# The last matrix product of an expert and feed-forward chain, from seven block products with its output turned

### What does this kernel compute?

```python
attn_out = _attn_ref(q, k, v)                      # decayed linear attention, (4, 8, 768, 64)
x = attn_out.transpose(0, 2, 1, 3).reshape(B * S, H * D)          # (3072, 512)
# one of 8 experts for each token
out = np.zeros((N, D), dtype=np.float32)
for e in range(E):
    mask = e_idx == e
    h = np.maximum(x[mask] @ w1[e], 0.0)           # w1[e] 512 x 1024
    out[mask] = gate_w[mask, None] * (h @ w2[e])   # w2[e] 1024 x 512
# feed-forward for all tokens
h = out @ w_in                                     # 512 x 2048
g = h * (1.0 / (1.0 + np.exp(-1.702 * h)))
return g @ w_out                                   # 2048 x 512
```

### What does the change do?

The down-projection takes seven block products too. A block is 512 tokens by 1024 hidden channels, and 1024 hidden channels by 256 outputs. A group has 7 x 8 = 56 steps of one product and 128 hidden channels, each with 6 matmuls: 336 in a group instead of 384. In each, 128 hidden channels by 128 outputs of the weights are now stationary and 512 tokens move, so the output comes out turned, channels on partitions, and TensorE turns it back: 32 turns of 128 x 128 in a group.

The four sums of activation blocks are made by 8 DMAs each that add into `act_f` in place (`accum_op`), issued by GpSimd, with 8 plain copies to `act_kept` in DRAM and 8 within the core's memory: 48 DMAs of 256 KB in a group. So that only additions are needed, two of the four activation blocks are written negative (`gated`), and the weights of one product are negated as they are split. The sums of weight blocks for `w_out` are made by GpSimd in the expert phase, 8 more rounds of `mix_quads` beside the 8 for `w_in`. Partial products are kept by ScalarE (`keep_block`) and subtracted by VectorE (`add_block`); both copy turned output (`place_out`). The mixed inputs of the next group (`mix_x`, 4 in a group) move from VectorE to GpSimd for the groups after the first. The last half's stores wait for the last product, whose outputs are turned after the last matmul of the group, or, between groups, after the first product of the next one.

```diff
-NEXT_X = {2: (P1, 0), 4: (P5, 1), 6: (P6, 1), 7: (P3, 3), 9: (P7, 0), 10: (P2, 2), 12: (P4, 1)}
-NEXT_MIX = {3: (1, 1, 1, 0), 5: (2, 1, 3, 1), 8: (3, 0, 1, 0), 11: (4, 1, 2, 1)}
+NEXT_X = {4: (P1, 0), 9: (P5, 1), 14: (P6, 1), 18: (P3, 3), 23: (P7, 0), 28: (P2, 2), 33: (P4, 1)}
+KEEP_AT = {10: P1, 18: P5, 26: P6, 42: P7}
+ADD_AT = {34: P3, 43: P7, 50: P2}
+TURN_AT = {37: 0, 45: 1, 53: 2}
+PLACE_AT = {41: 0, 49: 1}
...
+            def sum_acts(g):
...
+                add = lambda dst, src: pool.dma_start(dst, src, accum_op=ALU.add)
...
+                def save(kk):
+                    pool.wait_ge(act_done, 4 * (PAIRS_F * g + kk) + 1)
+                    if g > 0:
+                        pool.wait_ge(act_summed[kk], summed_count(g - 1, P4))
+                    pool.dma_start(act_kept[kk], a(0, kk, 1)).then_inc(act_saved[kk % 2], DMA_INC)
...
+                def sum_p6(kk):
+                    pool.wait_ge(act_split, STEPS * g + PAIRS_F * P5 + kk + 1)
+                    pool.wait_ge(act_done, 4 * (PAIRS_F * g + kk) + 3)
+                    pool.wait_ge(act_summed[kk], summed_count(g, P5))
+                    add(a(0, kk, 1), a(1, kk, 1)).then_inc(act_summed[kk], DMA_INC)
+
+                def move(kk):
+                    pool.wait_ge(act_split, STEPS * g + PAIRS_F * P1 + kk + 1)
+                    pool.wait_ge(act_summed[kk], summed_count(g, P6))
+                    pool.dma_start(a(0, kk, 0), a(1, kk, 1)).then_inc(act_moved[kk % 2], DMA_INC)
+
+                def sum_p7(kk):
+                    pool.wait_ge(act_moved[kk % 2], turn_of(kk))
+                    pool.wait_ge(act_split, STEPS * g + PAIRS_F * P6 + kk + 1)
+                    add(a(0, kk, 0), act_kept[kk]).then_inc(act_summed[kk], DMA_INC)
...
+                for kk in range(PAIRS_F):
+                    sum_p6(kk)
+                    if kk == SPP:
+                        mix_x(1, P5, 1, 3, 1)
...
-                copy(act_hi[:, m % ACT_BUFS, :], act_f[:, f, p * HALF:(p + 1) * HALF]).then_inc(act_hi_done, 1)
+                if n in SUMMED:
+                    act.wait_ge(act_summed[kk], summed_count(g, n))
+                copy(act_hi[:, m % ACT_BUFS, :], act_operand(m)).then_inc(act_hi_done, 1)
...
+                if nth in (1, 4):
+                    nc.vector.scalar_tensor_tensor(here, src, -1.0, here, ALU.mult, ALU.mult).then_inc(act_done, 1)
+                else:
+                    tt(here, src, here, ALU.mult).then_inc(act_done, 1)
...
+            def turn_out(g, r):
+
+                for m in range(2):
+                    if r < 3:
+                        pe.wait_ge(down_added, 6 * g + 2 * r + m + 1)
+                    else:
+                        pe.wait_ge(last_kept[m], g + 1)
...
+                    for i in range(HT):
+                        last = turn(ps_turned[m][:, i, :], block[:, i * P:(i + 1) * P], identity)
+                    last.then_inc(out_turned, 1)
...
-                    last = split_products(ps_out[j][:, :], a(act_hi), a(act_lo), w(hi), w(lo), f == 0, f == FFC - 1)
...
+                for m in range(2):
...
+                    last = split_products(down_bank[product][m][:, :], hi[:, col:col + P], lo[:, col:col + P],
+                                          act_hi[:, step % ACT_BUFS, :], act_lo[:, step % ACT_BUFS, :],
+                                          kk == 0 and product in (P1, P5, P2, P4), kk == PAIRS_F - 1, skip=True)
```

More of the change, by code:

```diff
@@ L114, in out_count, with summed_count, kept_count, added_count @@
     return SPLITS * g + 2 * PAIRS_F + i + 1
+def summed_count(g, product):
+    return DMA_INC * (SUMS * g + SUMMED[product])
+def kept_count(g, product, m):
+    return 8 * g + 2 * (P1, P5, P6, P7).index(product) + m + 1
+def added_count(g, product, m):
+    return 6 * g + 2 * (P3, P7, P2).index(product) + m + 1
 IN_BUFS = 5
@@ L482, in piece_used, with out_block, block_done, out_place @@
             else:
-                eng.wait_ge(act_used, 2 * FFC * g + FPP * (k - PAIRS_F) + FPP)
+                eng.wait_ge(act_used, STEPS * g + SPP * (k - PAIRS_F) + SPP)
+        def out_block(product, m):
+            return {P3: h_sum[:, m, :], P4: h_sum[:, m, :], P7: (h_sum[:, 2, :], y_out[:, 0:HALF])[m],
+                    P2: kept_rows[:, m, :]}[product]
+        def block_done(eng, g, n, m):
+            if m == 0:
+                eng.wait_ge(down_done, PRODUCTS * g + n + 1)
+            else:
+                eng.wait_ge(act_used, STEPS * g + PAIRS_F * n + PAIRS_F)
+        def out_place(r, m):
+            side, half = PLACE_OF[PLACED[r]]
+            col = (2 * half + m) * P
+            return f_out[:, side * HT:(side + 1) * HT, col:col + P]
+        def act_operand(m):
+            n, kk = divmod(m, PAIRS_F)
+            late, side = OPERAND[n]
+            return act_f[:, kk + PAIRS_F * late, side * HALF:(side + 1) * HALF]
         def steering(eng, col, low, high):
@@ L777, in mix_quads, with sum_p5, sum_p4, mix_x @@
                 pool.dma_start(dst, mix_in[:, buf, :]).then_inc(quads_stored[buf], DMA_INC)
+            def sum_acts(g):
+                a = lambda late, kk, side: act_f[:, kk + PAIRS_F * late, side * HALF:(side + 1) * HALF]
+                q = lambda i: xT4[:, i]
+                sub = lambda dst, x, y: nc.gpsimd.tensor_tensor(dst, x, y, ALU.subtract)
+                add = lambda dst, src: pool.dma_start(dst, src, accum_op=ALU.add)
+                turn_of = lambda kk: DMA_INC * (PAIRS_F // 2 * g + kk // 2 + 1)
+                def save(kk):
[3 more added lines that the diff above has]
+                    pool.dma_start(act_kept[kk], a(0, kk, 1)).then_inc(act_saved[kk % 2], DMA_INC)
+                def sum_p5(kk):
+                    pool.wait_ge(act_done, 4 * (PAIRS_F * g + kk) + 2)
+                    pool.wait_ge(act_saved[kk % 2], turn_of(kk))
+                    add(a(0, kk, 1), a(0, kk, 0)).then_inc(act_summed[kk], DMA_INC)
+                def sum_p6(kk):
[11 more added lines that the diff above has]
+                    add(a(0, kk, 0), act_kept[kk]).then_inc(act_summed[kk], DMA_INC)
+                def sum_p4(kk):
+                    pool.wait_ge(act_split, STEPS * g + PAIRS_F * P7 + kk + 1)
+                    pool.wait_ge(act_done, 4 * (PAIRS_F * g + kk) + 4)
+                    pool.wait_ge(act_summed[kk], summed_count(g, P7))
+                    add(a(0, kk, 1), a(1, kk, 0)).then_inc(act_summed[kk], DMA_INC)
+                def mix_x(n, split, dst, x, y):
+                    if g + 1 == GROUPS:
+                        return
+                    if n == 0:
+                        pool.wait_ge(fT_copied, GT * (g + 2))
+                    else:
+                        pool.wait_ge(x_split, PRODUCTS * (g + 1) + split + 1)
+                        pool.wait_ge(x_mixed, 4 * (g + 1) + n)
+                    sub(q(dst), q(x), q(y)).then_inc(x_mixed, 1)
+                for kk in range(PAIRS_F):
+                    save(kk)
+                    if kk > 0:
+                        sum_p5(kk - 1)
+                sum_p5(PAIRS_F - 1)
+                mix_x(0, None, 1, 1, 0)
+                for kk in range(PAIRS_F):
+                    sum_p6(kk)
+                    if kk == SPP:
+                        mix_x(1, P5, 1, 3, 1)
+                mix_x(2, P1, 0, 1, 0)
+                move(0)
+                for kk in range(PAIRS_F):
+                    if kk + 1 < PAIRS_F:
+                        move(kk + 1)
+                    sum_p7(kk)
+                    if kk == SPP:
+                        mix_x(3, P6, 1, 2, 1)
+                for kk in range(PAIRS_F):
+                    sum_p4(kk)
@@ L808, in _ @@
                     pool_step(it * XG_BUFS + (FIRST_LOOPED + j), (FIRST_LOOPED + j) % XG_BUFS)
+                    if j < MIX_BUFS:
+                        hold(quads_stored[j], DMA_INC * (HEAD_LOOPS * per_buf + 1))
+                        load_quads(done_rounds + MIX_BUFS + j, j)
             fetch_first(range(FIRST_BUFS, GT))
+            for buf in range(MIX_BUFS):
+                mix_quads(done_rounds + MIX_BUFS + buf, buf, HEAD_LOOPS * per_buf + 2)
             with pool.Fori(READY_LOOPS, TILE_LOOPS) as it:
@@ L986, in out_hi @@
                 piece_used(act, piece - HI_BUFS)
-                copy(w_hi[piece % HI_BUFS][:, 0:PIECE], comb_f[piece % COMB_BUFS][:, 0:PIECE]).then_inc(w_hi_done, 1)
+                sign = -1.0 if i * SPP // PAIRS_F == NEGATED else 1.0
+                nc.scalar.activation(w_hi[piece % HI_BUFS][:, 0:PIECE], comb_f[piece % COMB_BUFS][:, 0:PIECE], ACT.Copy,
+                                     scale=sign).then_inc(w_hi_done, 1)
             def sums(g, k, product):
@@ L1019, in split_act, with keep_block, place_out @@
                     act.wait_ge(act_done, 4 * PAIRS_F * (g + 1))
-                copy(act_hi[:, m % ACT_BUFS, :], act_f[:, f, p * HALF:(p + 1) * HALF]).then_inc(act_hi_done, 1)
-            def take_out(g, p, i):
-                act.wait_ge(out_done, (2 * g + p) * (HT - 1) + i + 1)
```

(104 more changed lines are left out.)

142 lines of the change are left out of this document (76 added, 66 removed).

### Where does the old version spend its time?

The page is one execution under the profiler, slowest core; times in us unless marked ns, Lnnn a source line. Parts: engine busy times, 40 slices in busy tenths (PEclk is TensorE's granted clock), DMA queues, the critical chain, the costliest instruction groups (busy, mean ns, idle before and its releaser), DMA issues.

```text
span 963.8 us, 16746 instructions
## 1 busy us (share of the span) xinstructions
PE 946.2 (98%) x5941; PEld 776.0 (81%) x5942; DVE 485.7 (50%) x759; ACT 410.1 (43%) x657; POOL 247.9 (26%) x279
## 2 busy tenths in 40 slices
PE   7999999999999999999999999999999999999997
PEld 5878877888888888887788888888888888888886
DVE  2487684222222222234756875456687545766453
ACT  1435522222222222233666654356665435564442
POOL 3435426655334765200220001032000200000001
PEclk7999999999999999999999999999999999999999
DMA  7788496656335656211442334464123445222342
GB/s 256 244 288 315 188 196 190 238 197 210 118 125 171 202 193 249 65 47 68 161 157 66 88 89 152 142 208 131 68 86 90 152 142 164 89 87 88 100 133 74
DMA packets 51721, 145.19 MB, mean 151 GB/s; under 512 B 6204, under 2 KB 6372, under 8 KB 47540
## 3 DMA queue, kind: packets, MB, share of 16 engines
q1 hardware_dynamic: 30160, 85.50, 27.8%
q0 software_dynamic: 11504, 40.74, 12.8%
q10 hardware_dynamic: 9972, 17.89, 5.3%
HBM read 100.81 MB, written 34.90 MB: 141 GB/s over the span
## 4 chain that ended last, share of the span: by engine, by line
PE 94%; DMA 2%; issue 1%; DVE 1%; ACT 1%; POOL 0%; SPq 0%; POOLq 0%; ACTq 0%; DVEq 0%
PE bank L1738 27%; PE bank L1740 26%; PE bank L1739 26%; PE bank L1622 2%; PE bank L1777 2%; PE bank L1648 2%; DMA qk_in<-qk 2%; PE bank L1657 1%; PE bank L1600 1%; PE bank L1638 1%; PE bank L1609 1%; PE bank L1863 1%; PE bank L1668 1%; PE bank L1682 1%; PE bank L1689 0%
## 5 line engine op out<-in xcount | busy, mean ns | idle before, releaser
L1740 PE MATMUL bank<-w_hi,act_lo 128*128 128x512 f32 x384 | 150.3, 391 | 0.0
L1738 PE MATMUL bank<-w_hi,act_hi 128*128 128x512 f32 x384 | 150.1, 391 | 0.0
L1739 PE MATMUL bank<-comb_lo,act_hi 128*128 128x512 f32 x384 | 150.0, 391 | 0.0
L1738 PE MATMUL bank<-mix_hi,w_hi 128*128 128x512 f32 x336 | 131.8, 392 | 1.8 <-ACT h_sum L835 0.8
L1740 PE MATMUL bank<-mix_hi,comb_lo 128*128 128x512 f32 x336 | 131.6, 392 | 0.0
L1739 PE MATMUL bank<-mix_lo,w_hi 128*128 128x512 f32 x336 | 131.0, 390 | 0.0
L835 ACT ACTIVATE w_hi<-comb 128x1024 fp32r<-128x1024 f32 x96 | 96.0, 1002 | 75.9 <-PE bank L1740 73.2
L784 POOL DMA_INDIRECT out<-f_out,token_idx x24 | 26.1, 1088 | 385.7 <-ACT f_out L835 303.0
L1497 DVE TENSOR_TENSOR comb_lo<-comb,w_hi 128x1024 fp32r<-128x1024 f32 x48 | 58.7, 1224 | 72.5 <-ACT w_hi L835 71.8
L1162 DVE TENSOR_TENSOR hT_lo<-bank,hT_hi 128x512 fp32r<-128x512 f32 x52 | 35.8, 691 | 117.8 <-ACT hT_hi L835 117.8
L1503 DVE TENSOR_TENSOR h_sum<-bank,h_sum 128x512 f32<-128x512 f32 x72 | 49.5, 689 | 78.9 <-PE bank L1740 78.7
(11 more groups left out here) (238 smaller groups left out, 1642.1 us busy)
## 6 DMA issues: line engine op xcount, KB each, us to landing
comb<-w_comb SPq DMA_DIRECT2D x24, 1024.0 KB, 5.1
comb<-w_out SPq DMA_DIRECT2D x48, 512.0 KB, 3.6
qk_in<-qk SPq DMA_DIRECT2D x24, 512.0 KB, 5.0
raw<-w SPq DMA_DIRECT2D x24, 512.0 KB, 6.3
weights<-raw POOLq DMA_DIRECT2D x16, 512.0 KB, 4.1
w_comb<-mix_in POOLq DMA_DIRECT2D x8, 1024.0 KB, 4.3
y_slots<-y_out ACTq DMA_DIRECT2D x26, 256.5 KB, 4.3
v_in<-v SPq DMA_DIRECT2D x24, 256.0 KB, 5.6
```

Source lines behind the costliest of these rows:

```text
L1738: mm(dst, hi, w_hi, start=first, stop=False, skip_group_check=skip)
L1739: mm(dst, hi, w_lo, start=False, stop=False, skip_group_check=skip)
L1740: return mm(dst, lo, w_hi, start=False, stop=last, skip_group_check=skip)
```

### How fast was the old version?

| | before |
|---|---|
| time, median of 3 (lowest, highest) | 966.37 us (964.51, 967.23) |
| profiled execution: time, span | 965.33 us, 963.8 us |
| PE busy | 946.2 us, 98% |
| DVE busy | 485.7 us, 50% |
| ACT busy | 410.1 us, 43% |
| POOL busy | 247.9 us, 26% |
| mean granted TensorE clock | 0.994 |
| DMA | 145.19 MB, mean 151 GB/s |

### What happened to the run time?

Change in run time: +6.6%.

The changed kernel took 1029.57 us, median of four (1026.64 to 1032.45), against 966.52 us (964.51 to 967.23), the kernel before, with one more execution than above: a ratio of 1.0656, interval 1.0619 to 1.0692. It is 6.6% slower, far outside the predicted range of 948 to 976 us. The profiled execution has a span of 1030.9 us, 67.1 us more than before.

What follows compares the result with a forecast made beforehand. The prediction took TensorE to bound the down-projection before the change: -33 us of matmuls, +10 of turns and +6 of end gave -17 us, plus an estimated 12 us of waits. It forecast 961 us, range 948 to 976.

Steps and rivals of the forecast that it cites:

- TensorE bounds the stage, and each matmul taken out is worth 0.23 us: Down-projection: TensorE's operands are always ready and matmuls start every 0.23 us, so starts removed and waits made decide the time.
- 33 us off, 10 us of turns and 6 us of end: Down-projection: 144 matmuls removed save 33 us, 96 added turns cost 10 us, a longer end about 6 us.
- The sum without waits: Whole kernel: matmuls removed, turns added and longer end give -33 + 10 + 6 = -17 us, before any TensorE waits.
- Stops of TensorE of 3 to 6 us a group, 12 us in all: Down-projection: bursts of piece, input split and subtraction together make TensorE wait 3 to 6 us a group, 12 in all.
- nearly full, 73 us of work in 77 us: Down-projection: VectorE has 46 us of short and 27 us of long operations in a group of 77 us.
- The adding transfers have ten or more steps of time: Activation sums: adding DMAs mostly have ten or more steps; tightest is the copy then sum for the seventh product.
- The strongest way to the other side, 980 us: Down-projection: VectorE or the DMA chain behind GpSimd's waits sets the pace, 10 us or more a group; slower given 0.25.

### Why was the prediction wrong?

The kernel was forecast at 961 us and took 1029.57 us. The main cause: with seven products a step feeds TensorE for 1.4 us instead of 2.8 us, and three buffers of split activations keep two steps in hand, so that delays of its operands which it did not feel before now stop it. In the three down-projections it stood still or ran slowly for 63 us, against 33 us of matmuls saved. A second cause costs 18 us: the rounds in which GpSimd sums the blocks of w_out finish late. Four edits together took most of both away: the rounds left out, the sums of activations cut to 16 of 512 columns, the next group's mixed inputs subtracted by VectorE, and the hi part of each weight piece in a buffer of its own. With them the kernel, which then leaves out most of the sums, took 966.22 us.

**TensorE bounds the stage, and each matmul taken out is worth 0.23 us.** The first half held before the change only. The matmuls do still start 0.23 us apart in the changed down-projection where nothing stops them. But they were not the bound any more: TensorE's busy share fell from 98% to 92%.

**33 us off, 10 us of turns and 6 us of end.** Eight turns made the gap between two matmuls in the down-projection 0.8 us longer, as forecast. The end grew by 7.8 us, a little more than the 6 forecast, and eight of the turns stand in both terms, which is 0.8 us counted twice. With all four edits the three down-projections had about 17 us of stops left. Then -33 + 10 + 8 + 17 is 2 us, and timed beside the kernel before that kernel took 1.0019 times as long (1.0007 to 1.0032), 2 us more. The sum without waits was sound.

**Stops of TensorE of 3 to 6 us a group, 12 us in all: this is the step that failed.** They were 24, 22 and 18 us. VectorE was named as nearly full, 73 us of work in 77 us, and its bursts as what makes TensorE wait. The work was counted a little high: VectorE is busy for 73 us of a down-projection only when it also makes the four mixed inputs, 5 us, that the forecast left to GpSimd. And it was not what cost the time: when those four subtractions of 1.22 us were given back to it in each of two groups, the first down-projection became 5.4 us and the second 1.7 us shorter. Such bursts can still stand in the 17 us that all four edits left. Three other things starve the chain that makes TensorE's operands (ScalarE rounds, VectorE subtracts, here called a split):

- *Weight pieces land late.* A piece of 512 KB serves four steps, so one is needed every 5.5 us. With the sums' transfers beside them they land in 5.2 us median and up to 9.5 us, and ScalarE waits for them for 18.4 us. With the sums cut to 16 of 512 columns, the same transfers with the same waits, they land in 3.5 us and ScalarE never waits. That alone gave 15 us. With the other two causes taken away first, down-projections of 94.3, 92.5 and 90.9 us were left; with the sums cut as well (and the rounds for w_out, which lie ahead of this stretch, left out) they were 86.0, 86.0 and 82.9 us, 23 us less. The 94.3, 92.5 and 90.9 us are from that kernel's fastest execution, 9 us under its median; by the median times the step is about 30 us. The other two gave 7 us or less alone, so this is the largest single one, worth 15 to 30 us by what else is taken away.
- *GpSimd's subtractions hold VectorE.* A split of 0.69 us lasts 2.9 to 3.7 us while GpSimd subtracts a mixed input of the next group, eight times out of eight; with the subtractions on VectorE the longest was 0.77 us. The Trainium skill, page "SBUF — State Buffer", section "SBUF: two separate sides", says that a VectorE operation with two SBUF inputs and a GpSimd operation that reads SBUF shut each other out of a shared port pair for a whole instruction; by that, the trace agrees: a split reads two SBUF tensors, and it ended 0.56 us behind the subtraction each time. The other way round it was seen as well: with the sums on 16 columns, a GpSimd subtraction of 2.7 us with a VectorE subtraction of 1.22 us inside it took 3.5 us.
- *The hi buffer is free too late.* The hi part of a weight piece is written where that of the piece before the last lay. That makes a stop of 0.3 us, near the end of a group of 0.9 us, before most fourth steps. With a buffer of its own for each piece these stops went, but the time fell by only 6 us, as the next late piece was then waited for in full, 6.2 us once.

They cover for each other: of the 301 us of the three down-projections the edits against them took 15, 7 and 4 us one at a time, 26 in sum, and 46 us together, with the rounds for w_out left out as well. The edits against the last two took 23 us together while the sums were made in full, and 31 us once these were cut and the rounds left out. The single figures of 7 and 4 us are of the size of the spread: without the rounds for w_out, which end before this stretch, it was 5.6 us shorter too. The third group shows it without the held splits, as GpSimd subtracts nothing there: it took 97.0 us as changed, 89.7 with the sums cut, 96.6 and 90.9 in two kernels with a hi buffer for each piece, and 82.9 with both.

**The adding transfers have ten or more steps of time.** Right, as far as ScalarE's waits show it, and beside the point. It hardly ever waited for a sum (0.9 us once, in one of the runs). The forecast asked when the sums would be ready and not what their traffic would do to the transfers beside them.

**The strongest way to the other side, 980 us.** It named VectorE, or the chain of sums queued behind GpSimd's waits, as the pace. The side was right, but the pace was set by neither, and the size was 50 us short.

**What was not in it at all: the eight rounds for w_out.** The forecast put them at nothing, without a reason. The last is stored at about 432 us, ScalarE waits 20.8 us for it, as its next output takes the same memory, and TensorE stands idle for 15.4 us. Without them the time was 1011.33 us, 18 us less. In two profiles without them the up-projection began at 452.8 and 453.7 us, in five with them at 470.7 to 474.8 us.

What stays open: the most of some 17 us of stops with all four edits, of which 1.5 us stand at the second and third step of each group; whether more than three buffers for split activations would take them away, as no run had more, so that the two steps in hand are the limit is argued and not shown; why the late transfers fall where they do; and how much of the run-to-run spread (1006.6 to 1017.4 us in three executions with mixed inputs on VectorE and a hi buffer for each piece) is theirs.

### What carries over to other kernels?

When a change shortens the step in which buffers are refilled, count for each refill the whole chain (transfer, rounding, subtraction, split) against the steps in hand, and not each engine's busy time. Work that leaves the critical engine for transfers still takes from the transfers beside it: ask which load has least to spare, here 5.5 us for one that took 3.6. Work put on an idle engine earlier in the kernel costs nothing only if it ends before its buffers are needed for something else.

### What did the runs show of the hardware?

- A GpSimd subtraction of 128 x 1024 took 2.7 us against 1.22 us on VectorE, and held a VectorE split of two SBUF inputs for its length. VectorE operations with one input in PSUM were not seen to be held: the 52 subtractions `hT_lo` kept their mean of 691 ns with eight more rounds of GpSimd sums beside them, and the 20 of them that overlapped a GpSimd operation on two SBUF inputs in the changed kernel's trace, 11 of these one of the sums, took 678 to 693 ns.
- The sums' transfers use up more of the DMA engines than their bytes say. The queue of GpSimd moved 91.08 MB in 33.6% of 1030.9 us, with sums of 16 columns 54.51 MB in 18.1% of 1012.6 us: 36.6 MB in 163 us of all 16 engines, 224 GB/s. The queue of the weights moved 82.35 MB in 25.1%, 259 us, 318 GB/s; with the sums on 16 columns it took 24.9% of 1012.6 us, 252 us. So its packets were hardly slower beside the sums, though its pieces landed late.
- A stop of TensorE of 3.3 us was followed by a granted clock of 0.50, 1.2 GHz, for about 6 us, and one of 3.2 us in the same trace, a little over 1 us after its end, by about 3 us of it. So a long stop costs more than its length: 14 matmuls at 0.43 us cost 2.8 us more.
